# Keeping VectorE's and GpSimd's subtractions apart in a fused attention and two-block feed-forward kernel

**Trace summary.** How to read it: one execution, slowest core, us unless ns; L and a number is a source line. 1 busy time by engine, 2 the same in 40 slices (tenths; PEclk the granted TensorE clock), 3 DMA queues, 4 the chain that set the end, 5 groups by cost and what they waited for, 6 DMA issues and landing times.

```text
span 595.2 us, 8251 instructions
## 1 busy us (share of the span) xinstructions
PE 575.4 (97%) x2976; PEld 501.9 (84%) x2976; DVE 312.3 (52%) x668; ACT 228.9 (38%) x432; POOL 224.4 (38%) x208
## 2 busy tenths in 40 slices
PE   6889999997999999999999998999999999999997
PEld 2677888885889988898888987989888989899896
DVE  6476656487444345743445777433345644444443
ACT  3477664562333334343236323534325221212210
POOL 5356464215455568000317975344577100000000
PEclk9899999999999999999999999899999999999999
DMA  8877630065544374444414273445464334434602
GB/s 241 245 211 219 187 115 24 2 229 194 193 147 151 119 300 162 151 159 160 159 36 142 88 254 151 177 161 194 160 260 158 133 134 136 148 147 159 230 0 107
DMA packets 26913, 94.38 MB, mean 159 GB/s; under 512 B 7821, under 2 KB 8057, under 8 KB 23289
## 3 DMA queue, kind: packets, MB, share of 16 engines
q1 hardware_dynamic: 26320, 93.41, 45.1%
q10 hardware_dynamic: 552, 0.44, 0.3%
HBM read 64.42 MB, written 28.84 MB: 157 GB/s over the span
## 4 chain that ended last, share of the span: by engine, by line
PE 85%; DVE 7%; issue 3%; ACT 2%; DMA 2%; SPq 0%; POOL 0%; DVEq 0%; ACTq 0%; POOLq 0%
PE bank L557 81%; PE bank L660 1%; DMA v_turned<-v_t 1%; DVE neg_scores L1034 1%; DVE in_t L1016 1%; DVE down_w L1016 1%; ACT hidden L915 1%; PE bank L592 1%; PE bank L590 1%; PE bank L591 1%; DVE t_in L1076 1%; DVE bank L1099 1%; ACT probs L818 1%; DVE natural L1070 1%; DMA v_far<-v_mean 1%
## 5 line engine op out<-in xcount | busy, mean ns | idle before, releaser
L557 PE MATMUL bank<-down_w,hidden 128*128 128x512 f32 x1008 | 271.2, 397 | 1.3 <-DVE natural L1070 1.3
L557 PEld LDWEIGHTS bank<-down_w,hidden 128*128 128x128 f32 x1008 | 185.9, 189 | 27.2 <-issue 1.6
L915 ACT ACTIVATE hidden<-bank 128x384 fp32r<-128x384 f32 x112 | 55.0, 491 | 258.2 <-DVE bank L1099 185.6
L557 PE MATMUL bank<-in_t,up_even 128*128 128x384 f32 x588 | 120.7, 340 | 3.5 <-DVE hidden L1091 3.3
L557 PE MATMUL bank<-in_t,up_odd 128*128 128x384 f32 x588 | 119.4, 338 | 0.4 <-DVE hidden L1091 0.4
L557 PEld LDWEIGHTS bank<-in_t,up_even 128*128 128x128 f32 x588 | 106.5, 189 | 13.1 <-DVE hidden L1091 4.2
L557 PEld LDWEIGHTS bank<-in_t,up_odd 128*128 128x128 f32 x588 | 105.8, 188 | 9.5 <-DVE hidden L1091 0.8
L1091 DVE SCALAR_TENSOR_TENSOR hidden<-bank,hidden 128x384 fp32r<-128x384 f32 x112 | 62.4, 557 | 90.8 <-ACT hidden L915 90.7
L1143 DVE TENSOR_TENSOR u<-bank,p 128x384 f32<-128x384 f32 x28 | 15.6, 557 | 86.0 <-PE bank L557 86.0
L1099 DVE TENSOR_TENSOR bank<-bank,u 128x384 f32<-128x384 f32 x84 | 47.4, 564 | 19.5 <-PE bank L557 14.8
L1016 DVE TENSOR_TENSOR down_w<-raw_down,down_w 128x1024 fp32r<-128x1024 f32 x28 | 44.6, 1593 | 0.0
(11 more groups left out here) (92 smaller groups left out, 622.3 us busy)
## 6 DMA issues: line engine op xcount, KB each, us to landing
raw_down<-w_ch SPq DMA_DIRECT2D x28, 512.0 KB, 3.3
up_kept<-up_even SPq DMA_DIRECT2D x7, 1792.0 KB, 8.2
up_kept<-up_odd SPq DMA_DIRECT2D x7, 1792.0 KB, 8.2
up_even<-up_kept SPq DMA_DIRECT2D x7, 1792.0 KB, 7.5
up_odd<-up_kept SPq DMA_DIRECT2D x7, 1792.0 KB, 7.1
raw_up<-w_ch SPq DMA_DIRECT2D x14, 512.0 KB, 4.5
k_sb<-k_w SPq DMA_DIRECT2D x16, 273.0 KB, 4.2
v_own<-v_w SPq DMA_DIRECT2D x8, 390.0 KB, 3.3
```

The source lines that it names most:

```text
L557: return nc.tensor.matmul(dst, lhs, rhs, start=start, stop=stop, skip_group_check=True)
L915: nc.scalar.activation(hidden[:, q % 2, f, 0, h * HN:(h + 1) * HN], src, ACT.Relu).then_inc(hid_high, 1)
```

**Starting point.**

| | before |
|---|---|
| time, median of 3 runs | 595.18 us (594.17 to 596.35) |
| profiled execution, own time | 596.95 us |
| its span | 595.2 us |
| mean granted TensorE clock | 0.993 |
| PE busy | 575.4 us (97%) |
| PEld busy | 501.9 us (84%) |
| DVE busy | 312.3 us (52%) |
| ACT busy | 228.9 us (38%) |
| POOL busy | 224.4 us (38%) |

**Reference program.**

```python
# attention: 2 x 8 heads x 768 x 64, a window of 16 beside block summaries of 32 keys (max) and values (mean)
scores_all = np.concatenate([scores_l_m, scores_s], axis=-1)
a = softmax(scores_all); attn = a @ np.concatenate([v, v_sum], axis=2)
x = attn as (2, 768, 512)
# block 1: token mixing, then channels (512 -> 1536 -> 512)
h = np.maximum(xt @ w_tok1, 0.0) @ w_tok2
u = x + h.transpose(0, 2, 1)
x = u + np.maximum(u @ w_ch1, 0.0) @ w_ch2
# block 2: layer norm with a gain, then channels (512 -> 2048 -> 512)
xn = (x - mu) / np.sqrt(var + 1e-06) * g_ln
out = x + np.maximum(xn @ w_ch1, 0.0) @ w_ch2
```

**Change tried.**

- The token weights' low parts are subtracted on GpSimd, not VectorE.
- low_first(6), an input's low part in pair 0, goes to GpSimd; low_down(0) is done ahead of pair 0, and ScalarE's high_down(0) sooner.
- GpSimd's low_sums waits until VectorE's low_down of the pair is done.
- Of the layer norm's six small scale operations only the reciprocal stays on VectorE; the rest are GpSimd's. Sqrt and the scaled copies (normed) are placed later, some in the next pair.
- The additions add_out and row_stats are spread, one in each place, behind an operation after which ScalarE does a relu.
- TensorE turns the last tile (first_tile) after one matmul group of mix_hidden instead of three.
- A spacer buffer shrinks from 608 to 512 elements, so the buffers behind it move by 384 bytes in each partition.

```diff
-            room = sb(b_, "room", [P, 608])
+            room = sb(b_, "room", [P, 512])
...
+            def tok_low_part(k):
+                pool.wait_ge(tok_high, k + 1)
+                nc.gpsimd.tensor_tensor(tok_w[:, 1, k, :], tok_stage[:], tok_w[:, 0, k, :].bitcast(F32), ALU.subtract
+                                        ).then_inc(tok_split, 1)
+                pool.wait_ge(tok_split, k + 1)
...
+            def low_first(i):
+                pool.wait_ge(in_high, i + 1)
+                nc.gpsimd.tensor_tensor(in_t[:, i, 1], raw_block(i), in_t[:, i, 0].bitcast(F32), ALU.subtract
+                                        ).then_inc(first_low_pool, 1)
+
+            def row_scales(ln):
+                r, tt = rstd, nc.gpsimd.tensor_tensor
+                pool.wait_ge(inverse, ln + 1)
+                tt(r[:, 1], r[:, 0], r[:, 0], ALU.mult).then_inc(newton, 1)
...
+                tt(shift[:], moments[:, :, 0], r[:, 2], ALU.mult).then_inc(newton, 1)
+                pool.wait_ge(newton, 6 * ln + 6)
...
                     split_x(2 * r)
+                    if r < TOK_CH:
+                        tok_low_part(r)
                     split_x(2 * r + 1)
...
                 if making:
                     low_up(q + 1)
+                if q == 0:
+                    low_first(6)
+                if making and j < PAIRS_OF[g] - 1:
+                    pool.wait_ge(down_low, q + 1)
                 if making:
                     low_sums(q + 1)
+                if SCALE_AT.get(g) == j:
+                    row_scales(g - 1)
...
             pe.wait_ge(scored, 2 * NTILE)
-            for t in range(GT):
+            mix_hidden(1, 1, 0, score_bank[0])
+            first_tile(NT - 1)
+            for t in range(1, GT):
                 mix_hidden(1, 1, t, score_bank[0])
-            first_tile(NT - 1)
...
                 if q == 0:
                     high_input(0, 4)
+                    high_down(0)
                     high_input(0, 5)
...
+                if scaled:
+                    normed(g - 1, 2)
+                    normed(g - 1, 3)
...
+            def row_inverse(ln):
                 dve.wait_ge(dev_done, ln + 1)
                 if ln:
                     dve.wait_ge(nat_ready, NT * ln)
-                nc.vector.reciprocal(r[:, 0], dev[:]).then_inc(newton, 1)
...
+                nc.vector.reciprocal(rstd[:, 0], dev[:]).then_inc(inverse, 1)
...
                 nc.vector.tensor_tensor(u3[:], product_bank(q, 3)[:, 0:HN], p1[:], ALU.add).then_inc(u_made, 1)
-                low_down(q)
                 if q == 0:
                     add_mixed(1, 2, o_bank[0])
-                    low_first(6)
+                else:
+                    low_down(q)
                 if opening:
-                    add_out(g - 1, 2)
-                    if g == 1:
-                        row_stats(0, 0)
-                if scaling:
-                    row_scales(g - 1)
+                    add_out(g - 1, 1)
+                if opening and g == 1:
+                    row_stats(0, 1)
...
+                if g == 2 and j == 2:
+                    row_inverse(1)
...
-                if r < TOK_CH and t == 4:
-                    tok_low_part(r)
...
             sum_first(3, blk(1, 0), t_in[:, 1])
+            low_down(0)
             for q in range(NQ):
                 pair(q)
```

More of the change, by code:

```diff
@@ L222, in build @@
         first_sum = sem("first_sum")
+        first_low_pool = sem("first_low_pool")
+        inverse = sem("inverse")
         in_turned = sem("in_turned")
@@ L502, in sum_inputs @@
                 pool.wait_ge(t_made, 4 * g)
+            def low_first(i):
[6 more added lines that the diff above has]
+                tt(r[:, 1], r[:, 0], r[:, 0], ALU.mult).then_inc(newton, 1)
+                pool.wait_ge(newton, 6 * ln + 1)
+                tt(r[:, 2], r[:, 1], var[:], ALU.mult).then_inc(newton, 1)
+                pool.wait_ge(newton, 6 * ln + 2)
+                nc.gpsimd.tensor_scalar(r[:, 1], r[:, 2], -0.5, 1.5, ALU.mult, ALU.add).then_inc(newton, 1)
+                pool.wait_ge(newton, 6 * ln + 3)
+                tt(r[:, 3], r[:, 0], r[:, 1], ALU.mult).then_inc(newton, 1)
+                pool.wait_ge(newton, 6 * ln + 4)
+                nc.gpsimd.tensor_scalar(r[:, 2], r[:, 3], -1.0, None, ALU.mult).then_inc(newton, 1)
+                pool.wait_ge(newton, 6 * ln + 5)
+                tt(shift[:], moments[:, :, 0], r[:, 2], ALU.mult).then_inc(newton, 1)
+                pool.wait_ge(newton, 6 * ln + 6)
             def low_input(g, i):
@@ L705, in up @@
                 use[0] += 1
-                if q == 0:
+                if q == 0 and i < 6:
                     pe.wait_ge(in_low, i + 1)
+                elif q == 0:
+                    pe.wait_ge(first_low_pool, 1)
                 elif j == 0:
@@ L856, in copy_batch @@
                 if i == 0 and g == 1:
-                    act.wait_ge(in_low, 7)
+                    act.wait_ge(in_low, 6)
+                    act.wait_ge(first_low_pool, 1)
                 if i == 0 and g > 1:
@@ L903, in high_down, with deviation @@
                 nc.scalar.copy(down_w[:, q % 2, :, 0, :], raw_down[:, q % 2]).then_inc(down_high, 1)
+            def deviation(ln):
+                act.wait_ge(ln_step, LN_STEPS * (ln + 1))
+                nc.scalar.activation(dev[:], var[:], ACT.Sqrt).then_inc(dev_done, 1)
             def normed(ln, j):
@@ L921, in pair @@
                 scaling = SCALE_AT.get(g) == j
+                scaled = j and SCALE_AT.get(g) == j - 1
                 act.wait_ge(up_done, 7 * q + 1)
@@ L937, in pair @@
                     high_input(0, 6)
-                high_down(q)
+                else:
+                    high_down(q)
+                if scaled:
+                    normed(g - 1, 4)
+                    normed(g - 1, 5)
                 if making and not (g and j == 0):
                     high_sums(q + 1)
-                if scaling:
-                    act.wait_ge(ln_step, LN_STEPS * g)
-                    nc.scalar.activation(dev[:], var[:], ACT.Sqrt).then_inc(dev_done, 1)
+                if scaling and g == 2:
+                    deviation(1)
                 if ending:
@@ L950, in pair @@
                     high_sums(q + 1)
-                if scaling:
-                    normed(g - 1, 0)
-                    normed(g - 1, 1)
+                if scaling and g == 1:
+                    deviation(0)
                 if ending:
@@ L958, in pair @@
                 high_hidden(q, 2, product_bank(q, 5)[:, 0:HN])
-                if scaling:
-                    normed(g - 1, 2)
-                    normed(g - 1, 3)
                 if ending:
@@ L965, in pair @@
                 high_hidden(q, 3, product_bank(q, 6)[:, 0:HN])
-                if scaling:
-                    normed(g - 1, 4)
-                    normed(g - 1, 5)
                 if ending:
                     high_input(g + 1, 5)
+                if scaling:
+                    normed(g - 1, 0)
+                    normed(g - 1, 1)
                 for b in range(BATCHES_AT[g][j]):
@@ L1056, in low_x @@
                    x_split[:, b, 0, t_at, d_at]).then_inc(x_low_end, 1)
-            def tok_low_part(k):
-                dve.wait_ge(tok_high, k + 1)
-                lo(tok_w[:, 1, k, :], tok_stage[:], tok_w[:, 0, k, :]).then_inc(tok_split, 1)
             def low_h(b, m, src):
@@ L1116, in row_moments @@
                 nc.vector.tensor_scalar(var[:], moments[:, :, 1], EPS_LN, None, ALU.add).then_inc(ln_step, 1)
-            def row_scales(ln):
-                r = rstd
+            def row_inverse(ln):
                 dve.wait_ge(dev_done, ln + 1)
@@ L1139, in pair @@
                 opening = g > 0 and j == 0
-                scaling = SCALE_AT.get(g) == j
+                middle = g == 1 and j == 1
+                behind = g == 2 and j == 1
                 dve.wait_ge(up_done, 7 * q + 2)
@@ L1146, in pair @@
                     low_first(4)
[L1147 to L1150, removed]
+                if middle:
+                    row_stats(0, 3)
+                if behind:
                     row_stats(1, 0)
-                    row_stats(1, 1)
                 low_hidden(q, 0, product_bank(q, 2)[:, 0:HN])
@@ L1158, in pair @@
                     add_out(g - 1, 0)
[L1159 to L1163, removed]
+                if opening and g == 1:
+                    row_stats(0, 0)
+                if middle:
+                    row_stats(0, 4)
+                if behind:
+                    row_stats(1, 1)
                 dve.wait_ge(up_done, 7 * q + 4)
                 nc.vector.tensor_tensor(u3[:], product_bank(q, 3)[:, 0:HN], p1[:], ALU.add).then_inc(u_made, 1)
-                low_down(q)
                 if q == 0:
                     add_mixed(1, 2, o_bank[0])
-                    low_first(6)
+                else:
+                    low_down(q)
                 if opening:
-                    add_out(g - 1, 2)
```

(28 more changed lines are left out.)

**After the run.** The edit saved 1.4% of the run time.

The changed kernel takes 588.1 us (median of four runs, 587.07 to 588.99) against 594.88 us (594.17 to 596.35, four runs): ratio 0.9864, 95% interval 0.9836 to 0.9891. By the medians that is 6.8 us less; the forecast was 589.0 us, 6.2 us less than the 595.18 us it started from. The ratio by itself would be 8.1 us less; the quotient of the two medians, 0.9886, lies within its interval, and in later sets of runs the kernel before had medians of 596.88 to 597.3 us. So the gain is about 7 to 8 us.

What follows compares the result with a forecast made beforehand. TensorE was taken as the bound: other engines' savings count only where it stands still. Gains of 3.0 + 3.0 + 0.2 = 6.2 us from 595.18 us gave 589.0 us, range 586.0 to 592.6.

Steps and rivals of the forecast that it cites:

- pair 0: Early low_down and low_first(6) on GpSimd shorten VectorE's work there; 3 us taken of about 4.4 us TensorE idle time.
- 1.1 us for the clock: At 372 us: granted clock 0.97 from 350 to 400 us, about 1.5 us lost, 1.1 us of gain taken.
- attention: Left unchanged: VectorE loses four subtractions, but TensorE is busy 49.23 of 50 us at 50 to 100 us.
- the opening of group 1: At 225 to 250 us, where TensorE idles 0.4 us: a further gain of 0.2 us.
- scale pair: At 372 us, low_down beside GpSimd and six small operations delay the next sum; gain 1.9 + 1.1 us.
- The feared cost: Token weights' four subtractions on GpSimd, 1.9 us each, stand ahead of x's splits, key sums and SyncE's loads.
- worst case: All four subtractions reach TensorE (7.6 us), 1.9 us gaps open at three group openings: near 602 us; chance of slower 0.04.

**Why the prediction was right.**

The kernel went from 594.88 to 588.1 us (ratio 0.9864, interval 0.9836 to 0.9891). The main cause is that VectorE's additions, for which TensorE waits, no longer stand behind VectorE work from SBUF that GpSimd's work holds up: such work has left the list ahead of them, or no longer meets GpSimd's. Two places carry most of it: pair 0 with the one behind it (36.69 to 34.10 us) and the pair with the layer norm's scale operations with the one behind it (35.92 to 32.08 us, of which about 1.4 us are a clock fall that some executions lack). The forecast, 589.0 us, named both and was 0.9 us off, and that it came so near is partly luck, because errors cancelled. In the traces, without the clock fall, the two places gave 2.4 and 2.3 us (with its 1.1 us for the clock the forecast had 6.0 us for them), attention 1.2 us (forecast 0), the opening of group 1 0.8 us (forecast 0.2) and the rest about 1.1 us (forecast 0), while the start was 0.3 us longer, which differs as much between any two traces. That makes 7.5 us, the spans' 9.0 us without the clock fall.

- Pair 0, forecast 3.0 us: measured 2.59 us less, minus 0.19 us lost ahead of it, 2.4 us. The early low_down(0) with low_first(6) on GpSimd gave 1.72 us when done alone; putting first_tile back gave up 0.83 us of the pair and returned 0.18 us ahead of it. The mechanism held; the term was 0.6 us too large. What was left, 1.33 us ahead of the first downward product, was a wait for additions whose banks that product does not touch; waiting later gave another 1.30 us.
- The scale pair, forecast 1.9 us of idle time and 1.1 us of clock: without the clock fall the stretch went from 34.42 us (kernel with only the spacer changed, gap 1.92 us) to 32.08 us, 2.3 us; with it 3.84 us. The size was right within 0.8 us either way; the account of it was incomplete. It had the meeting of low_down with GpSimd and six small operations as two separate delays, cured by the wait and by the move. With the wait alone low_down fell to 1.22 us, but a subtraction of GpSimd then met the small operations, one of six elements took 2.27 us, and TensorE still waited 1.44 us. In the kernel before they already met: as the rows below show, three of the six ended with a GpSimd addition and took 0.48, 0.59 and 0.60 us, where each takes 0.17 us elsewhere, 1.2 of their 2.4 us. With the scale operations back on VectorE in the changed kernel the gap was 1.46 us; with the wait taken away from the changed kernel it was gone all the same, and the cost about 0.6 us.
- Attention, forecast unchanged: the step that failed. TensorE's busy 49.23 of 50 us between 50 and 100 us was read as the whole of it. TensorE waited 2.5 us in three waits for VectorE's masking of scores: two of them, at 34 and 45 us, lie ahead of the window that was read, and the third, 0.77 us at 56 us, is all that the window lacks. With the token weights moved alone, the 33 tiles from tile 12 took 70.73 us instead of 72.53; in the changed kernel 71.36 us.
- The feared cost was there, but small: GpSimd spreads the key maxima later, and TensorE waited 0.94 us for it once with the token weights moved alone, 0.49 us in the changed kernel. The forecast's worst case had 7.6 us.
- The opening of group 1, forecast 0.2 us: 0.81 us, with the 0.4 us wait gone. With the old spacer in the changed kernel it was 0.68 us, so the spacer has 0.13 us of it. Which of the spread additions does it was not tried apart.
- The spacer was not priced at all. With the old spacer in the changed kernel, the stretch from pair 2 to the end took 1.25 us more, since a pair without a turned batch takes 15.75 instead of 15.69 us.

The small scale operations in the kernel before, beside GpSimd's additions:

```profile
366.47 1.50 POOL L465 TENSOR_TENSOR sums_up<-raw_up 128x256 f32<-128x256 f32 x1 [0.17 <-POOL up_odd L484]
...
367.52 0.48 DVE L1126 TENSOR_TENSOR rstd<-rstd 128x6 f32<-128x6 f32 x1
...
368.06 0.74 POOL L467 TENSOR_TENSOR sums_up<-sums_up,raw_up 128x256 f32<-128x256 f32 x1
368.24 0.59 DVE L1130 TENSOR_SCALAR rstd<-rstd 128x6 f32<-128x6 f32 x1
...
368.88 0.76 POOL L469 TENSOR_TENSOR sums_up<-raw_up 128x256 f32<-128x256 f32 x1
369.07 0.60 DVE L1134 SCALAR_TENSOR_TENSOR shift<-moments,rstd 128x6 f32<-128x6 f32 x1
```

The changes tried alone measured ratios of 0.9947 (token weights), 0.9956 (pair 0), 0.9974 (wait) and 0.998 (spacer), each uncertain by about 0.002; the trace, not these, tells the parts apart.

The rule behind the main cause is in the Trainium skill, page "SBUF — State Buffer", section "SBUF: two separate sides": VectorE operations with two SBUF inputs (against a GpSimd operation that reads SBUF), or in a mode that uses both ports, and GpSimd's operations take one pair of ports exclusively, and whichever "starts first gets the pair for the whole instruction". The runs agree: with spare operations put in the last group of the changed kernel, VectorE's addition behind a started GpSimd addition ended 0.82 us after it, near its own 0.95 us, and GpSimd's took 0.33 us more behind a VectorE copy of 0.56 us. Whether that copy ran in such a mode no trace shows.

**What to carry to other kernels.**

Before adding a wait that keeps two engines' two-operand work apart, look at what comes next in either engine's list: a wait moves the meeting to the next two-operand operation, however small, and it pays in full only with that one moved as well. Price each place by TensorE's idle time there, and list every wait from the start on, not only those of one window, and count a lowered clock apart, since it comes in some executions only. One further step is shown by its trace: with the first downward product's wait put at the tiles whose banks it needs, the kernel took 586.43 us, ratio 0.9834 to the kernel before. With spare matmuls in the first gap as well it took 586.06 us (ratio 0.981), which is not told apart from it.

**What the runs showed of the hardware.**

- An operation of six elements with two SBUF operands takes 2.25 to 2.27 us on VectorE when it comes behind a started GpSimd subtraction of 2.43 us; the one just before it, which began with GpSimd's, took its own 0.17 us. In these rows it was not the size that counted, but which came first. An operation of six elements with one SBUF operand (a TENSOR_SCALAR) was held too: 0.59 us beside a GpSimd addition (368.24 us in the kernel before), against 0.17 us.
- VectorE's additions with one PSUM operand are not held: 0.54 us beside a GpSimd subtraction that ran at the time (135.13 us in the changed kernel), and 0.56 and 0.57 us beside another (361.85 and 362.52 us).
- Buffers moved by 384 bytes in each partition change pairs of 78 matmuls by 0.06 us, with the downward matmuls behind six upward ones starting after 1.04 instead of 1.06 us in part of the places, seen both when the change of place was made alone and when it was undone in the changed kernel. GpSimd's and VectorE's durations do not change. Why was not found.
- A TensorE gap of 1.87 to 1.92 us in the scale pair was followed by a granted clock of 0.66 to 0.72 over five microseconds in three kernels, and by 1.00 in one; gaps of 1.44 and 1.46 us were followed by 1.00, and the gap of 2.90 us in pair 0 of the kernel with the wait alone by 0.66 from 140 to 145 us. A mean of 0.66 or 0.72 is a stretch of which a part ran at the lower of the two levels, 1.2 GHz; one such fall cost about 1.4 us (35.92 against 34.42 us, less 0.06 us of the spacer).
